# State decay moved to ScalarE, one mask instruction for two score banks, and VectorE turning the later MLP blocks from piecewise loads

**Profile.** One profiled execution on the slowest core, in us unless ns is written; L12 is line 12 of the kernel. 1 busy time (PEld: TensorE's weight loads), 2 busy tenths in 40 slices (PEclk: granted clock), 3 DMA queues, 4 the chain that ended last, 5 costly groups with the idle time before them and its releaser, 6 DMA issues.

```text
span 440.4 us, 7405 instructions
## 1 busy us (share of the span) xinstructions
PE 421.1 (96%) x2790; PEld 358.7 (81%) x2790; DVE 247.2 (56%) x507; ACT 209.6 (48%) x483; POOL 75.0 (17%) x87
## 2 busy tenths in 40 slices
PE   7599999799999999999999999999999999999995
PEld 3588878578999999999778888887888888788883
DVE  8589996656797967868636344343232343323323
ACT  1356656736686856857546433344233244322321
POOL 4985774310121021021000000000000000000000
PEclk9889988699999999999999999999999999999998
DMA  8999993156777696594753100001000001000002
GB/s 240 262 286 319 293 356 107 70 188 239 243 260 258 224 361 203 192 360 163 237 201 121 37 0 0 1 0 73 0 1 0 1 1 71 2 0 1 0 0 77
DMA packets 28811, 60.04 MB, mean 136 GB/s; under 512 B 2580, under 2 KB 19633, under 8 KB 28770
## 3 DMA queue, kind: packets, MB, share of 16 engines
q1 hardware_dynamic: 26978, 54.78, 38.1%
q0 software_dynamic: 1792, 4.73, 2.8%
HBM read 49.25 MB, written 10.82 MB: 136 GB/s over the span
## 4 chain that ended last, share of the span: by engine, by line
PE 84%; DVE 5%; DMA 3%; ACT 3%; issue 3%; POOL 1%; SPq 0%; DVEq 0%; POOLq 0%
PE ps L1592 23%; PE ps L1594 23%; PE ps L1593 23%; PE ps L1619 3%; PE ps L1477 3%; PE ps L1517 2%; PE ps L1544 2%; DMA x_stage<-y_dram 1%; DMA tm_in<-in_krv_tm 1%; PE ps L1664 1%; PE ps L1536 1%; PE ps L1773 1%; PE ps L1511 1%; ACT dv L780 1%; DVE w_lo L1158 1%
## 5 line engine op out<-in xcount | busy, mean ns | idle before, releaser
L1307 DVE SCALAR_TENSOR_TENSOR u_sb<-t_sb,ps 128x512 f32<-128x512 f32 x48 | 33.1, 689 | 119.3 <-ACT t_sb L957 119.3
L957 ACT ACTIVATE t_sb<-ps,three 128x512 f32<-128x512 f32 x48 | 33.1, 689 | 115.3 <-PE ps L1594 115.3
L1592 PE MATMUL ps<-h_hi,w_hi 128*128 128x512 f32 x144 | 57.5, 399 | 0.3 <-DVE h_lo L1313 0.2
L1594 PE MATMUL ps<-h_hi,w_lo 128*128 128x512 f32 x144 | 56.8, 395 | 0.0
L1592 PE MATMUL ps<-x_hi,win_hi 128*128 128x512 f32 x144 | 56.5, 392 | 0.0
L1593 PE MATMUL ps<-x_lo,win_hi 128*128 128x512 f32 x144 | 56.3, 391 | 0.0
L1594 PE MATMUL ps<-x_hi,win_lo 128*128 128x512 f32 x144 | 56.2, 390 | 0.0
L1593 PE MATMUL ps<-h_lo,w_hi 128*128 128x512 f32 x144 | 56.0, 389 | 0.0
L1592 PE MATMUL ps<-w_hi,h_hi 128*128 128x384 f32 (+1 forms) x128 | 44.5, 347 | 1.0 <-DVE h_lo L1181 0.7
L1594 PE MATMUL ps<-w_hi,h_lo 128*128 128x384 f32 (+1 forms) x128 | 43.0, 336 | 0.0
L1593 PE MATMUL ps<-w_lo,h_hi 128*128 128x384 f32 (+1 forms) x128 | 42.9, 336 | 0.0
(11 more groups left out here) (143 smaller groups left out, 798.3 us busy)
## 6 DMA issues: line engine op xcount, KB each, us to landing
raw<-in_w SPq DMA_DIRECT2D x14, 1536.0 KB
tm_in<-in_krv_tm SPq DMA_DIRECT2D x12, 576.0 KB, 7.1
xs_dram<-fill SPq DMA_DIRECT2D x4, 772.0 KB, 8.0
dm_in<-in_rk_dm SPq DMA_DIRECT2D x16, 192.0 KB, 9.1
raw_in<-in_w_in SPq DMA_DIRECT2D x8, 384.0 KB
raw<-in_w_out SPq DMA_DIRECT2D x2, 1536.0 KB, 7.2
xg<-xs_dram SPq DMA_DIRECT2D x7, 386.0 KB, 7.2
x_stage<-y_dram SPq DMA_DIRECT2D x3, 768.0 KB, 5.5
```

What stands on the lines that cost most here:

```text
L957: nc.scalar.activation(t_sb[n % 2][:, :], ps[:, 3 + n % 3, :], ACT.Relu, bias=three[:, 0:1]).then_inc(t_done, 1)
L1307: nc.vector.scalar_tensor_tensor(out=u_sb[n % 2][:, :], in0=t_sb[n % 2][:, :], scalar=6.0, in1=ps[:, 3 + n % 3, :], op0=ALU.min, op1=ALU.m ...
L1592: mm(o, a_hi, b_hi, start=first, stop=False)
L1594: return mm(o, a_lo, b_hi, start=False, stop=last)
```

**Old kernel.**

- median of three runs: 439.5 us
- the profiled execution: 442.13 us
- its span, first to last instruction: 440.4 us
- mean granted TensorE clock: 0.974 of full
- TensorE busy: 421.1 us (96%)
- VectorE busy: 247.2 us (56%)
- ScalarE busy: 209.6 us (48%)

**Task.**

```python
for t in range(S):                       # S = 768, batch 2, 8 heads of 48 channels
    cur = np.einsum('bhd,bhe->bhde', u[None] * kt, vt)
    y[:, :, t] = np.einsum('bhd,bhde->bhe', rt, state + cur)
    state = w[None, :, :, None] * state + np.einsum('bhd,bhe->bhde', kt, vt)
```

**Patch.**

- `next_state`: a new `decay(n)` on ScalarE multiplies the state by the decay into a new tensor `faded` with four activations, at the end of ScalarE's chunk n-1; VectorE then adds the new contribution with one `tensor_tensor` in place of four `scalar_tensor_tensor`.
- `mask_scores`: one instruction over both banks in place of two.
- MLP blocks 1 and 2: the load of each is four DMAs of 32 partitions, in runs of 32 channels (128 bytes), placed so that VectorE's transpose of 32x32 squares gives channels on partitions. `x2_turn` (one 128x512 VectorE transpose for each channel group, steps f = 12, 13, 14) takes the place of TensorE's four transposes at f = 13, 14, 15. ScalarE and VectorE split from `xt` in SBUF, not from PSUM. Block 0 is as it was.

```diff
+            def decay(n):
+                b, c = n % 2, n // 2
+                act.wait_ge(state_ready, PAIRS * n)
+                for a in range(PAIRS):
+                    i = nc.scalar.activation(faded[:, a, :], state[b][c % 2][:, a, :], ACT.Copy,
+                                             scale=wpow[:, 1, 7, a:a + 1])
+                i.then_inc(decayed, 1)
...
                 if n >= 4 and n % 2 == 0:
                     sum_exp((n - 4) // 2)
+                if 2 <= n + 1 < NT - B:
+                    decay(n + 1)
...
-                for h in range(2):
-                    nc.vector.tensor_tensor(score[n % 2][:, h, :, :],
-                                            ps[:, h, :].rearrange("p (a t) -> p a t", t=P),
-                                            mask[:, :].unsqueeze(1).to_broadcast([P, PAIRS, P]),
-                                            ALU.mult).then_inc(masked, 1)
+                nc.vector.tensor_tensor(score[n % 2][:, :, :, :].rearrange("p h a t -> p (h a) t"),
+                                        ps[:, 0:2, :].rearrange("p h (a t) -> p (h a) t", t=P),
+                                        mask[:, :].unsqueeze(1).to_broadcast([P, HEADS, P]),
+                                        ALU.mult).then_inc(masked, 1)
...
-                for a in range(PAIRS):
-                    nc.vector.scalar_tensor_tensor(out=state[b][(c + 1) % 2][:, a, :], in0=state[b][c % 2][:, a, :],
-                                                   scalar=wpow[:, 1, 7, a:a + 1], in1=new[:, a, :], op0=ALU.mult,
-                                                   op1=ALU.add).then_inc(state_ready, 1)
+                dve.wait_ge(decayed, n - 1)
+                nc.vector.tensor_tensor(state[b][(c + 1) % 2][:, :, :], faded[:, :, :], new, ALU.add
+                                        ).then_inc(state_ready, PAIRS)
...
+            y_blocks = y_dram.rearrange("(q t b) (k i a) -> q i b k t a", t=BLK * P // 32, b=32, k=DC, a=32)
             for q in range(NB):
                 sp.wait_ge(y_sent[0], 16 * E)
                 sp.wait_ge(y_sent[1], 16 * (E - 1 if q == 0 else E))
-                sp.dma_start(x_stage[:, q * BLK:(q + 1) * BLK, 0:D], y_rows[q]).then_inc(ld_y[q], 16)
+                if q == 0:
+                    sp.dma_start(x_stage[:, 0:BLK, 0:D], y_rows[q]).then_inc(ld_y[q], 16)
+                    continue
+                for i in range(4):
+                    sp.dma_start(blocks_of(q)[32 * i:32 * (i + 1), :], y_blocks[q, i]).then_inc(ld_y[q], 16)
...
+            def x2_turn(q, k):
+                if k == 0:
+                    dve.wait_ge(ld_y[q], 64)
+                if q > 1 or k > 1:
+                    dve.wait_ge(x2_lo_done, DC * q + k - 1)
+                nc.vector.transpose(xt[(DC * q + k) % 2][:, :], blocks_of(q)[:, k * BLK * P:(k + 1) * BLK * P]
+                                    ).then_inc(x2_turned, 1)
...
+                    if f > F2C - DC - 2 and not last and f < F2C - 1:
+                        x2_turn(q + 1, f - (F2C - DC - 1))
...
-                    if f >= F2C - DC and not last:
-                        turn_x2(q + 1, f - (F2C - DC))
```

More of the change, by code:

```diff
@@ L109, in bass_linear_attention_moe_mlp @@
     y_t = put("y_t", [PD, PAIRS, P])
+    faded = put("faded", [PD, PAIRS, DH])
     rk = put("rk", [P, D])
@@ L132, in bass_linear_attention_moe_mlp @@
     h_lo = put("h_lo", [P, FC * MAIN], F32R)
+    turned_at = top[0]
     xg = [put(f"xg{i}", [P, 2, ROW]) for i in range(2)]
@@ L142, in bass_linear_attention_moe_mlp @@
     top[0] = zone4
+    xt = [at(f"xt{i}", [P, BLK * P], F32, turned_at + 4 * BLK * P * i) for i in range(2)]
     t_sb = [put(f"t_sb{i}", [P, BLK * P]) for i in range(2)]
@@ L253, in out_bank, with x2_bank, blocks_of, x2_turned_in @@
         return 5 if (e, m) == (0, 0) else 4 if (e, m) == (0, 1) else 4 + m
-    def x2_bank(q, k):
-        return (6, 7, 2)[k] if q == 0 else 6 + (q * DC + k) % 2
+    def x2_bank(k):
+        return (6, 7, 2)[k]
+    def blocks_of(q):
+        return x_stage[:, BLK * q:BLK * (q + 1), :].rearrange("p j n -> p (j n)")[:, 0:BLK * D]
+    def x2_turned_in(q, k):
+        return ps[:, x2_bank(k), :] if q == 0 else xt[(DC * q + k) % 2][:, :]
     with ExitStack() as ctx:
@@ L297, in bass_linear_attention_moe_mlp @@
         state_ready = sem("state_ready")
+        decayed = sem("decayed")
         rk_done = sem("rk_done")
@@ L949, in x2_split_hi @@
                 act.wait_ge(x2_turned, DC * q + k + 1)
-                nc.scalar.activation(x2_hi[q % 2][:, k, :], ps[:, x2_bank(q, k), :], ACT.Copy).then_inc(x2_hi_done, 1)
+                nc.scalar.activation(x2_hi[q % 2][:, k, :], x2_turned_in(q, k), ACT.Copy).then_inc(x2_hi_done, 1)
             def hidden(n):
@@ L1299, in x2_split_lo @@
                 dve.wait_ge(x2_hi_done, DC * q + k + 1)
-                nc.vector.tensor_tensor(x2_lo[q % 2][:, k, :], ps[:, x2_bank(q, k), :], x2_hi[q % 2][:, k, :].bitcast(F32),
+                nc.vector.tensor_tensor(x2_lo[q % 2][:, k, :], x2_turned_in(q, k), x2_hi[q % 2][:, k, :].bitcast(F32),
                                         ALU.subtract).then_inc(x2_lo_done, 1)
+            def x2_turn(q, k):
[5 more added lines that the diff above has]
+                                    ).then_inc(x2_turned, 1)
             def hidden(n):
@@ L1472, in scores @@
                 if n >= 1:
-                    pe.wait_ge(masked, 2 * n)
+                    pe.wait_ge(masked, n)
                 for a in range(PAIRS):
@@ L1512, in outputs @@
                                rk_sc[b][lanes, 0, a, :], start=a < 2, stop=False, skip_group_check=True)
-                pe.wait_ge(masked, 2 * n + 2)
+                pe.wait_ge(masked, n + 1)
                 for a in range(PAIRS):
@@ L1764, in _, with turn_x2 @@
             half_second(LAST, 1, range(1, FC - 2))
[L1766 to L1771, removed]
+            def turn_x2(k):
+                pe.wait_ge(ld_y[0], 16)
                 for j in range(BLK):
-                    t = nc.tensor.transpose(ps[:, x2_bank(q, k), j * P:(j + 1) * P],
-                                            x_stage[:, BLK * q + j, k * P:(k + 1) * P], ident[:, :])
+                    t = nc.tensor.transpose(ps[:, x2_bank(k), j * P:(j + 1) * P],
+                                            x_stage[:, j, k * P:(k + 1) * P], ident[:, :])
                 t.then_inc(x2_turned, 1)
             for k in range(DC):
-                turn_x2(0, k)
+                turn_x2(k)
             half_second(LAST, 1, range(FC - 2, FC))
@@ L1809, in project, with mlp_block @@
                         m.then_inc(o_done[i], 1)
-            def mlp_block(q, last):
+            def mlp_block(q):
                 for f in range(F2C):
@@ L1821, in _ @@
             for q in range(NB):
-                mlp_block(q, q == NB - 1)
+                mlp_block(q)
             with pe.If(good < 1):
```

**Estimate beforehand.** TensorE was taken to bound the kernel, narrowly in the attention loop. From 439.5 us, -2.7 us (MLP) and +1.7 us (state) made -1.0 us, forecast 438.5 us; the 8-in-10 range ran from 434.6 to 441.5 us.

**After the run.** Faster: a run takes 0.6% less time than it did.

On one chip, in alternation, the changed kernel took **438.61 us** (median of 20 runs, 435.52 to 445.19) and the kernel before 441.11 us (median of 20, 438.52 to 447.05). The ratio is **0.994, 95% interval 0.9917 to 0.9964**: 2.6 us faster, with 1.6 to 3.7 us around it (the ratio leaves out the runs that are more than 1.5% above the fastest of their kernel). The time forecast was 438.5 us, and "within 1%" held. That the two times agree so well is partly luck. The forecast took 1.0 us from 439.5 us, the median of the three runs then known; twenty runs put the kernel before at 441.1 us, and the change took 2.6 us from it. Two misses, 1.6 us each, cancelled: the start value was too low and the forecast gain too small.

What follows compares the result with a forecast made beforehand.

Steps and rivals of the forecast that it cites:

- MLP transposes: MLP blocks 0 and 1: six steps each lose 0.46 us of TensorE transposes, -2.7 us.
- the moved wait: MLP blocks 0 and 1: the 0.42 us wait between matmuls moves one projection later, size unchanged, 0.
- VectorE's transposes: MLP steps: each VectorE transpose takes 0.69 us, covered by matmuls.
- The pieces: Loads of MLP blocks 1 and 2 in 128-byte pieces: 28 us a block at 73 ns a packet, hidden, cost 0.
- Rival D: Block 0, step 12: the pieces land late at 146 ns a packet, +7.7 us to 446.2 us; chance 0.08.
- The mask: Attention loop: one merged VectorE pass of 1.21 us against 1.29, -0.08 us on VectorE, left out of the sum.
- The state: Attention loop: 0.96 us of decay added on ScalarE makes TensorE wait, mostly after chooses 4 and 6; +1.7 us.
- Rival C: Attention loop: VectorE's lead wins, chunk 8's gap may vanish; 436.8 or 433.9 us; chance 0.34.
- lead absorbs the lateness: Attention loop: VectorE's lead merely absorbs ScalarE's lateness, leaving -2.7 us, 436.8 us; chance 0.22.
- A: Whole kernel: the main case, the summed forecast of 438.5 us, with 437.5 to 439.5 us around it; chance 0.38.
- Rival B: Attention loop after choose 4: a 1.3 us TensorE gap brings a second low-clock stretch, +2.4 us, 440.9 us; chance 0.20.
- The signs that were named: Profile after: MLP steps of 4.13 us, packets below 126 ns, y_t about 0.9 us later after chooses 4 and 6.

Runs made afterwards that it cites:

- f3_turn_again: The changed kernel with each of VectorE's six transposes done twice into the same tile; 439.18 us, ratio 0.9935 to the kernel before.
- e6_decay_twice: The changed kernel with ScalarE's four decay activations done a second time into memory nothing reads; 445.3 us, ratio 1.0059 to the kernel before.
- f1_early_again: The changed kernel with ScalarE's decay moved ahead of move_lg, second measurement of that program; 438.18 us, ratio 0.9919 to the kernel before.
- e1_after_again: The changed kernel measured once more with no edit; 440.74 us, ratio 0.9942 to the kernel before.
- e2_mlp_only: The changed kernel with mask and state update as before, so the MLP part alone; 439.69 us, ratio 0.9906 to the kernel before.
- e5_attn_only: The kernel before with the merged mask and the decay on ScalarE, MLP as before; 441.2 us, ratio 0.9976 to the kernel before.
- e7_late_sends: The changed kernel with decay ahead of move_lg and GpSimd's indirect DMAs of chunks 8 to 10 gathered behind chunk 10's products; 439.24 us, ratio 0.9939.

**Why the prediction was right, and where it was not.**

**MLP transposes, -2.7 us: right.** -2.55 us between the same matmuls, in ten profiles with this part against two without (199.91 to 200.00 and 202.46, 202.47). The missing 0.2 us are the next step: **the moved wait, 0**, is 0.51 us and was 0.42 in block 0, and is 0.42 and was 0.32 in block 1.

**VectorE's transposes, hidden: right.** 0.70 us against 0.69 taken; f3_turn_again shows that twice that is hidden too.

**The pieces, hidden: right in the result, wrong in the size.** 28 us for a block at 73 ns a packet; measured 15.8 ns, and both blocks together landed in under 14 us. A packet's price is neither constant nor by bytes: for a twelfth of the bytes it is 4.6 times less, so the load by pieces costs the engines 2.5 times that of long rows. This is the side on which the Trainium skill (DMA: Bandwidth & Descriptors, Specifications) puts transfers of under 512 bytes, below line rate, and the trace agrees: 128 bytes in 15.8 ns on 16 engines are 130 GB/s, where the rows of 1536 bytes in 73 ns had 337 GB/s. The pieces cost nothing here, since nothing waits for these loads. **Rival D fell** with it: it needed 126 ns.

**The mask, 0: right.** 1.21 to 1.23 us for the merged pass, 1.21 worked out.

**The state, +1.7 us: wrong in size.** The durations were right (0.34, 0.99 us), the chunks without a choose too (4.93 us against 4.94, +0.04 forecast), and e6_decay_twice shows that ScalarE's room is what limits. The term that failed is the one after the chooses of chunks 4 and 6, +0.96 and +0.52. I credited VectorE's lead of 0.5 us at choose 8 alone. But ScalarE's order there hangs on `below`, which is VectorE's, in every choose. In chunk 4 the exponentials come 1.05 us sooner: 0.44 us from the shorter state update, and the rest, as the records read, because the chain now gets through before GpSimd starts its products. GpSimd in the kernel before, then in the changed kernel (in these `below` ran from 36.14 for 0.82 us and from 33.98 for 0.17 us):

```profile
35.93 0.99 POOL L673 TENSOR_TENSOR rk<-tm_in 128x384 f32<-128x384 f32 x1
```
```profile
35.13 1.00 POOL L683 TENSOR_TENSOR kt_sc<-tm_in,tab_ktm 128x384 f32<-128x384 f32 x1 [3.08 <-DMA tm_in<-in_krv_tm]
```

`below` before began 0.21 us into GpSimd's rk and ended with it; after, the whole choose was over at 34.77 us, before kt_sc. GpSimd had waited for the load of k and v, and that load kept to its own time: kt_sc starts at 34.98 us before and 35.13 after, though TensorE is 1.75 us ahead. The lead of 0.44 us can be enough by itself: in f1_early_again the scores start at 35.92 us and kt_sc at 35.11, much as before, and `below` starts at 35.95 us, ahead of GpSimd's rk at 36.07, and takes 0.19 us. So chunk 4 is 0.15 us faster and not 0.96 slower (5.26 or 5.27 us in six of the seven profiles with one decay, 5.71 in e1_after_again, 5.40 to 5.57 in the four without), and chunk 6 is 5.37 us against 5.32. In all, the attention part costs 0.2 ± 0.5 us by e2_mlp_only and 0.2 ± 0.4 by e5_attn_only.

**Rival C**, that VectorE's lead wins, had this mechanism right and its price wrong. `cand` in chunk 8 is free again, as it said, but the next victim stands two instructions behind: onehot takes 1.64 us in the changed kernel. The low clock is not gone. In result (-2.6 us) the case "lead absorbs the lateness", -2.7 us (436.8 from 439.5), is the one that came closest to -2.6: I gave it 0.22 and A 0.38.

**Rival B**, a second stretch at the low clock, did not come from the gap after choose 4, which did not arise. The gap came ahead of the scores at 55.73 us instead, out of rk_sc, 2.61 us; the low stretch moved there. Over the runs the mean granted clocks of the changed kernel (0.978, and 0.975 in e1_after_again) and of the one before (0.975 to 0.977) are alike.

**The signs that were named.** Those of the MLP came: no transposes, steps of 4.13 us, x2_turn at 0.70 us without a wait, packets far below 126 ns. Those of the state did not: after choose 4 TensorE waits 0.19 us ahead of L1565 (L1528 before) and not more than 1 us. And one of the signs of being wrong did come: the granted clock fell in chunk 8 and not in chunk 9. VectorE never waited for `decayed`, and no wait for a DMA stands in blocks 0 and 1.

**What to carry to other kernels.**

Work moved from a late engine to one with room costs the room that is left *after* the first engine's lead has come through: follow the lead to each place where the second engine waits for the first. When a loop sits close to such waits, one profile is one draw of several; put the verdict on stretches that repeat to 0.1 us (here the MLP's matmuls) and on many runs, brought to one clock and not, since a change can cost time through the clock (e6_decay_twice). A transfer in small pieces must be priced by a measured packet of that size, and first by whether anyone waits for it.

**What the runs showed that I had not expected.**

**A VectorE instruction with both inputs in SBUF that meets a product of GpSimd is held until that one ends.** VectorE of the changed kernel, then GpSimd beside it:

```profile
53.06 2.61 DVE L1081 TENSOR_TENSOR rk_sc<-dm_in,tab 112x1024 f32<-112x1024 f32 x1
```
```profile
52.62 1.01 POOL L683 TENSOR_TENSOR kt_sc<-tm_in,tab_ktm 128x384 f32<-128x384 f32 x1
53.57 1.01 POOL L690 TENSOR_TENSOR rk<-tm_in 128x384 f32<-128x384 f32 x1
```

rk_sc takes 1.21 to 1.23 us by itself; here it is 1.4 us longer, held over the rest of kt_sc and the whole of rk. The plainest case is in e7_late_sends, where an instruction of 16 elements, 0.17 us by itself, starts 0.04 us behind GpSimd's rk and ends 0.02 us behind it. VectorE, then GpSimd:

```profile
56.99 0.98 DVE L1135 SCALAR_TENSOR_TENSOR cand<-below,iota8m 128x16 f32<-128x16 f32 x1
```
```profile
56.95 1.00 POOL L690 TENSOR_TENSOR rk<-tm_in 128x384 f32<-128x384 f32 x1
```

Only some instructions are held. In all twelve profiles, from 20 to 80 us, these are rk_sc, below, cand and onehot, whose two inputs are both in SBUF. The mask pass reads one of its two from PSUM, and in the changed kernel it takes 1.21 to 1.23 us with or without a GpSimd product beside it (the one at 35.17 us runs beside kt_sc). The new state's add and join, which read PSUM as well, stay at 0.34 or 0.35 us and at 0.54 to 0.56 us. It works the other way too: where rk_sc comes first, a GpSimd product of 1.00 us takes up to 2.08.

The Trainium skill (SBUF — State Buffer, SBUF: two separate sides) has VectorE and GpSimd share a pair of ports by an exclusive lock, which the first to start holds for the whole instruction (where VectorE has two inputs in SBUF, only against a GpSimd instruction that reads SBUF). The last pair agrees to 0.02 us, and the mask pass agrees as well. One thing that rule does not explain: the onehot of 1.64 us in the changed kernel starts at 57.14 us, 0.45 us into an indirect DMA of GpSimd (56.69 to 57.70) and 0.59 us ahead of rk, and still ends with rk. Why rk_sc is 1.23 us in some profiles and 2.6 in others of the same program stays open beyond the order of arrival seen in the two kernels with the early decay: nothing here fixed that order.

**The scatter from run to run goes with the mean granted clock.** 435.52 us at a mean granted clock of 0.992 and 445.19 at 0.964 are two runs of one program; the slope over all kernels is 3.4 us for each 0.01. No experiment shows what makes a run have more or less of the low clock.
